# A linear-attention kernel with two MLPs: narrower key loads, and another order in the first half of step 0

**Profile.** The page is one execution under the profiler, slowest core; times in us unless marked ns, Lnnn a source line. Parts: engine busy times, 40 slices in busy tenths (PEclk is TensorE's granted clock), DMA queues, the critical chain, the costliest instruction groups (busy, mean ns, idle before and its releaser), DMA issues.

```text
span 964.2 us, 23743 instructions
## 1 busy us (share of the span) xinstructions
PE 944.4 (98%) x10708; PEld 789.4 (82%) x10708; DVE 597.7 (62%) x905; ACT 304.2 (32%) x587; POOL 50.9 (5%) x38
## 2 busy tenths in 40 slices
PE   7999899999999999999999999999999999999998
PEld 5889888888888888888888888888888888888886
DVE  6787958755775686397448994544545445445443
ACT  5565353234233514423333321222122212112211
POOL 0000000000000000000006760000000000000000
PEclk7899999999999999999999999999999999999999
DMA  6952071043005202500005340010010010000000
GB/s 193 267 169 56 4 217 43 4 142 85 35 22 152 88 3 61 167 35 2 3 1 196 97 132 1 1 66 0 1 66 1 29 38 0 33 1 1 33 1 33
DMA packets 18741, 59.76 MB, mean 62 GB/s; under 512 B 2416, under 2 KB 2672, under 8 KB 18640
## 3 DMA queue, kind: packets, MB, share of 16 engines
q1 hardware_dynamic: 18640, 58.25, 19.8%
HBM read 48.80 MB, written 9.44 MB: 60 GB/s over the span
## 4 chain that ended last, share of the span: by engine, by line
PE 83%; DVE 2%; ACT 1%; issue 1%; DVEq 0%
PE banks L1017 37%; PE banks L1002 37%; PE banks L881 4%; PE banks L948 1%; PE banks L932 1%; PE banks L907 1%; PE banks L894 1%; PE banks L960 1%; DVE S L681 0%; DVE S L683 0%; ACT Yt L473 0%; ACT KU L401 0%; DVE A L645 0%; ACT A L401 0%; DVE pos L749 0%
## 5 line engine op out<-in xcount | busy, mean ns | idle before, releaser
L1017 PE MATMUL banks<-gh,wsp 128*128 128x512 f32 (+1 forms) x1248 | 397.7, 376 | 0.9 <-DVE y2T L791 0.9
L1017 PEld LDWEIGHTS banks<-gh,wsp 128*128 128x128 f32 x1248 | 230.3, 188 | 43.5 <-DVE gl L760 1.1
L1017 PE MATMUL banks<-gl,wsp 128*128 128x512 f32 (+1 forms) x624 | 232.7, 373 | 0.0
L765 DVE SCALAR_TENSOR_TENSOR pos<-pos,banks 128x512 f32<-128x512 f32 x96 | 66.0, 688 | 175.2 <-ACT pos L523 175.2
L523 ACT ACTIVATE pos<-banks,three 128x512 f32<-128x512 f32 x96 | 66.3, 691 | 283.9 <-PE banks L1002 283.9
L1002 PE MATMUL banks<-xh_even,wsp 128*128 128x512 f32 (+1 forms) x672 | 153.7, 364 | 0.1
L749 DVE SCALAR_TENSOR_TENSOR pos<-neg,minus_slopes,pos 128x512 f32<-128x512 f32 (+1 forms) x112 | 86.3, 770 | 105.0 <-ACT pos L514 105.0
L1002 PE MATMUL banks<-xh_odd,wsp 128*128 128x512 f32 x576 | 148.2, 392 | 0.0
L1017 PEld LDWEIGHTS banks<-gl,wsp 128*128 128x128 f32 x624 | 117.5, 188 | 19.7
L1002 PEld LDWEIGHTS banks<-xh_even,wsp 128*128 128x128 f32 x672 | 114.0, 188 | 20.4 <-ACT xh_even L479 0.8
L1002 PEld LDWEIGHTS banks<-xh_odd,wsp 128*128 128x128 f32 x576 | 106.9, 188 | 22.3
(11 more groups left out here) (70 smaller groups left out, 650.4 us busy)
## 6 DMA issues: line engine op xcount, KB each, us to landing
stage<-in_w_dram SPq DMA_DIRECT2D x32, 384.0 KB, 3.2
K<-in_k_dram SPq DMA_DIRECT2D x12, 448.0 KB, 3.8
R<-in_r_dram SPq DMA_DIRECT2D x12, 448.0 KB, 7.0
W<-in_w_dram SPq DMA_DIRECT2D x12, 448.0 KB, 4.9
KU<-in_k_dram SPq DMA_DIRECT2D x11, 448.0 KB, 4.2
A<-in_r_dram SPq DMA_DIRECT2D x11, 448.0 KB, 5.9
V<-in_v_dram SPq DMA_DIRECT2D x12, 384.0 KB, 7.0
xin<-x_dram SPq DMA_DIRECT2D x6, 768.0 KB, 5.9
```

Of the source, the lines that this page charges most:

```text
L765: nc.vector.scalar_tensor_tensor(out=pos[:, j], in0=pos[:, j], scalar=6.0, in1=psum[i % HR], op0=ALU.min, op1=ALU.mult).then_inc(g_ready, 1)
L1017: last = nc.tensor.matmul(psum[YBANK + window][:, 0:n], w_[a][:, window * 128:(window + 1) * 128], g_[b], start=(f == 0 and j == 0), stop= ...
```

**Timings so far.**

| | us |
|---|---|
| median of 3 runs | 968.74 |
| lowest, highest | 966.53, 969.35 |
| the profiled execution | 966.17 |
| its span in the profile | 964.2 |
| PE busy in it | 944.4 |
| PE loading the stationary operand (beside its products) | 789.4 |
| DVE busy | 597.7 |
| ACT busy | 304.2 |
| POOL busy | 50.9 |

**Task.**

```python
for t in range(S):                      # S = 768
    cur = einsum('bhd,bhe->bhde', u[None] * k[t], v[t])
    y[t] = einsum('bhd,bhde->bhe', r[t], state + cur)
    state = w[t][..., None] * state + einsum('bhd,bhe->bhde', k[t], v[t])
# x: [3072, 384] from y
h = x @ w_in;  g = maximum(h, 0) + alpha * minimum(h, 0);  x = g @ w_out     # d_ff = 2048
h = x @ w_in2; g = h * clip(h + 3, 0, 6) / 6;              out = g @ w_out2
```

**Patch.**

1. `level_scores`: the number of key columns loaded becomes 64 - 2^l for every level from 1 on, outside step 0's first half (before: for levels 4 and 5 alone). Levels 1, 2, 3 load 62, 60 and 56 columns.
2. `outer`: outside step 0's first half the products of a = 0 load 48 columns instead of 64; those of a = 1 loaded 48 already.
3. Step 0's first half: SP issues w ahead of r. DVE starts with K times u, K by the decay and the join of decays, and takes R after it; ACT keeps K ahead of its work on R.
4. The masks of level 4 stand ahead of the copies of level 5. These copies are split: block 0 on DVE, block 1 on ACT (ahead of the split of weight tile 2). The dummy product ahead of the results has 256 columns instead of 512.

```diff
-    IDLE = (1792, 0, 0, 0, 0, 0, 512, 0, 0, 0, 384)
+    IDLE = (1792, 0, 0, 0, 0, 0, 256, 0, 0, 0, 384)
...
                 load_k(0, 0)
+                load_w(0, 0)
                 load_r(0, 0)
-                load_w(0, 0)
...
+                def low_first(x):
+                    act.wait_ge(scored, scored_at(0, LV - 1, 0))
+                    act.wait_ge(masked, masked_at(0, LV - 2, 0))
+                    at = pair_banks(0, x)[0]
+                    src = banks[TB:TB + 32, at * 512:(at + 2) * 512].rearrange("p (a c) -> p a c", a=2)[:, :, 0:8 * 32]
+                    nc.scalar.copy(A[TB:TB + 32, 0:8, :, 32:64].rearrange("p q a j -> p a q j"),
+                                   src.rearrange("p a (q j) -> p a q j", q=8)).then_inc(low_copied, 2)
...
-                first_plain()
-                for l in range(LV):
-                    keep(l)
+                first_plain(0)
+                keep_k(0)
+                first_plain(1)
+                keep_r(0)
+                for l in range(1, LV):
+                    keep_k(l)
+                    if l < LV - 1:
+                        keep_r(l)
                     if l in (2, 4):
                         split_hi(l // 2 - 1)
+                low_first(FIRST[LV - 1])
                 split_hi(2)
...
                 def low_first(x):
                     dve.wait_ge(scored, scored_at(0, LV - 1, 0))
-                    dve.wait_ge(masked, masked_at(0, LV - 3, 0))
+                    dve.wait_ge(masked, masked_at(0, LV - 2, 0))
                     at = pair_banks(0, x)[0]
-                    for b in range(2):
-                        rows = slice(TB * b, TB * b + 32)
...
-                first_u()
-                next_level(0, 0, (0,))
+                first_u(0)
+                next_k(0, 0, (0,))
+                next_w(0, 0, (0,))
+                first_u(1)
+                next_r(0, 0, (0,))
...
                 mask(0, FIRST[LV - 3])
+                dve.wait_ge(masked, masked_at(0, LV - 3, 0))
+                mask(0, FIRST[LV - 2])
                 low_first(FIRST[LV - 1])
-                dve.wait_ge(low_copied, low_at(0, LV - 1, 0))
-                mask(0, FIRST[LV - 2])
...
-                    rows = TB - (1 << l) if l >= LV - (1 if is_first(c, gs) else 2) else TB
+                    rows = TB if l == 0 or is_first(c, gs) and l < LV - 1 else TB - (1 << l)
...
-                            rows = D if a else HB
+                            rows = D if a or c or g else HB
```

More of the change, by code:

```diff
@@ L416, in split_hi, with first_plain, keep_k @@
                                    stage1[:, e].rearrange("p (a c) -> p a c", a=2)).then_inc(hi_ready, 1)
[L418 to L425, removed]
+                def first_plain(i):
+                    x, to, par, loaded = ((K, KU, 0, loaded_k), (R, RU, 1, loaded_r))[i]
+                    src, dst = (columns(y, (0,)).rearrange("p (n e) -> p n e", e=2)[:, :, par] for y in (x, to))
+                    act.wait_ge(loaded[0], 16)
+                    nc.scalar.copy(dst, src).then_inc(first_copied, 1)
+                def keep_k(l):
                     if l:
@@ L432, in keep, with keep_r @@
                     nc.scalar.copy(halves(k_of[(l + 1) % 2], l)[1], halves(k_of[l % 2], l)[1]).then_inc(k_kept, 1)
-                    if l == LV - 1:
-                        return
+                def keep_r(l):
                     if l:
@@ L645, in mask_first, with first_u @@
                         nc.vector.tensor_tensor(A[:, 8 * g:8 * g + 8, a, :], src, mask, ALU.mult).then_inc(masked, 1)
-                def first_u():
+                def first_u(i):
                     by = u_col[0:PP].unsqueeze(2).unsqueeze(1).to_broadcast([PP, 2, NQ, TB])
[L650 to L654, removed]
+                    x, to, par, loaded = ((K, KU, 1, loaded_k), (R, RU, 0, loaded_r))[i]
+                    src, dst = (columns(y, (0,)).rearrange("p (b q i e) -> p b q i e", b=2, q=NQ, e=2)[:, :, :, :, par]
+                                for y in (x, to))
+                    dve.wait_ge(loaded[0], 16)
+                    nc.vector.tensor_tensor(dst, src, by, ALU.mult).then_inc(first_ready, 1)
                 def second_state(x):
@@ L694, in low_first @@
                     dve.wait_ge(scored, scored_at(0, LV - 1, 0))
-                    dve.wait_ge(masked, masked_at(0, LV - 3, 0))
+                    dve.wait_ge(masked, masked_at(0, LV - 2, 0))
                     at = pair_banks(0, x)[0]
-                    for b in range(2):
-                        rows = slice(TB * b, TB * b + 32)
-                        src = banks[rows, at * 512:(at + 2) * 512].rearrange("p (a c) -> p a c", a=2)[:, :, 0:8 * 32]
-                        nc.vector.tensor_copy(A[rows, 0:8, :, 32:64].rearrange("p q a j -> p a q j"),
-                                              src.rearrange("p a (q j) -> p a q j", q=8)).then_inc(low_copied, 2)
+                    src = banks[0:32, at * 512:(at + 2) * 512].rearrange("p (a c) -> p a c", a=2)[:, :, 0:8 * 32]
+                    nc.vector.tensor_copy(A[0:32, 0:8, :, 32:64].rearrange("p q a j -> p a q j"),
+                                          src.rearrange("p a (q j) -> p a q j", q=8)).then_inc(low_copied, 2)
                 def copy_second(x):
```

**Effect.** About level: a run takes 0.22% less time than it did.

| | before, us | after, us |
|---|---|---|
| median of 20 runs each | 966.95 | 964.69 |
| lowest, highest | 965.99, 969.35 | 961.44, 968.74 |
| the profiled execution (its span) | 966.17 (964.2) | 967.16 (965.2) |

The ratio is 0.9978 with a 95% interval of 0.9967 to 0.9988: some 2.1 us faster (1.2 to 3.2), less than the 2.9 us that were called a clear difference, and less than half of the 4.8 forecast. The time is inside the range, partly by luck: the range is wide, and before itself came out at 966.95, under the 967.7 from which the forecast counted. The kernel also scatters more: 7.3 us from lowest to highest, before 3.4. The profiled execution is among the longer ones of the changed kernel, longer than the profiled one of before. One trace shows both what the change saves and what takes it back, but a single execution is not the median.

The account below looks back on a forecast made before the run. TensorE (PE), busy 944.4 of 964.2 us, was taken to bound the kernel. Start 1.1 plus loads 3.7 made 4.8 us less, counted from the mean 967.7 to 962.9, say 963; range 959.0 to 966.8.

Parts of the forecast that it names:

- The loads: Level and outer products: fewer key columns shorten PE's stream by 3.7 us after the part lost to waits.
- The straight line over columns: Level products, levels 1 to 3: 0.027 us saved per column and block of 128 records, 2.07 us in all.
- the larger of a pair sets the pace: Outer products: the wider load times a mixed pair, so 48 columns everywhere save 0.22 us a block, 2.2 us.
- the share given back in the first third: Up to 130 us: half of the loads' 1.2 us there, 0.6 us, is lost to PE's waits.
- the start's 1.1 us: Before the first MLP tile: 2.1 us earlier, less 1.0 lost at half clock speed; 1.1 us gained, bounds 0 and 2.5.
- DVE is bound by its own order: Step 0's first half, loading w first: level 4 starts at 17.0 instead of 17.78 us, gaining 0.75 us.
- Copies and masks: Around level 5: masks in DVE's idle time, copies side by side; results 1.05 instead of 2.41 us after it, 1.36 gained.
- The clock's return: Around the first MLP tile: full clock again at 30.6 us as before, so 1.0 of the start's 2.1 us is lost.
- rival A: Start: the clock comes back before the first MLP tile; total gain 6.1 us, 961.6 us; chance 12%.
- C: Rival: the start gives nothing (longer level 5 break or late level 0), the loads 3.7 us; 964.0 us; chance 12%.
- D: Rival, levels 1 to 3: tiles with 62, 60 or 56 columns overlap worse; 4.0 us slower, 971.7 us; chance 5%.
- B: Rival: column counts move in steps of 16, so the levels give nothing; 3.1 us less, 964.6 us; chance 15%.

Follow-up runs that it names:

- e1: Kernel before with only the narrower key loads (parts 1 and 2), start as before; 964.18 us, ratio 0.9970 to the kernel before.
- e8: Kernel before plus two 768 KB memory-to-memory transfers that nothing reads, issued at about 28 us; 967.70 us, ratio 1.0000.
- e2: Changed kernel with key loads as wide as before, so only the new start (parts 3 and 4); 967.46 us, ratio 1.0008 to the kernel before.
- e3: Changed kernel, but ScalarE makes its level 5 copy ahead of the split of weight tile 1; 964.65 us, ratio 0.9980 to the kernel before.
- e10: New start with wide key loads, and step 1's transfers issued three weight tiles later; 965.22 us, ratio 0.9972 to the kernel before.
- e6: Kernel before with step 1's first-half transfers issued three weight tiles later; 966.54 us, ratio 0.9990 to the kernel before.
- e9: Changed kernel with ScalarE's level 5 copy ahead of tile 1's split and step 1's transfers three weight tiles later; 960.34 us, ratio 0.9928 to the kernel before.

**Why the prediction was right or wrong.**

- **The loads: right, per block and per step.** The straight line over columns and the rule that the larger of a pair sets the pace both held (2.01, 1.96, 1.85 and 0.94 us; 0.80 of 0.82 us a step). The sum was mis-sized by the share given back in the first third: 0.6 us of 1.2 was assumed. Of 1.4 us due at step 2, 0.7 are missing in the changed kernel's profile, 1.4 in e1's, and some 0.7 in the means over all profiles. The premise that a gain can be lost only up to 130 us was not read from a row either (the earlier trace rows have nothing between 130 and 250 us): from 130 to 150 us PE is idle 1.1 us before and 2.0 in e8. Measured 2.9 us, forecast 3.7, which is within the interval. In the aside on loads without overlap, 9.7 us should read 8.2 (14 columns x 128 records x 5.5 blocks x 0.83 ns); nothing hangs on it.
- **The failed step: the start's 1.1 us.** Measured alone (e2) it was 0.8 us lost (0.4 won to 1.9 lost). Two things failed. In the changed kernel's own profile no gain came out of the start at all (next two points). And where one did, in e2 and e3, it did not last: the sentence that VectorE is level with PE from 40 to 50 us, but "a shift of both survives", is wrong for these kernels. I looked for engines that could take up the shift, and for transfers that could come late, and read the break of 1.52 us in that very stretch in no row; the break in level 5 I did read, but only as a length that might move. Nor did the sum have a term for a second fall of the clock. The profiles show where the shift went: in e3, of 2.9 us won at the first MLP tile, 2.0 went into the breaks and 1.3 into the fall of the clock; in e2, of 1.1 us, 1.5 went into the first tiles at 1.2 GHz and 1.4 into the later fall. With step 1's transfers out of the way the same start is 3.5 us better (e10 against e2), and worth 1.7 us by the centres (e10 against e6).
- **w ahead of r, "DVE is bound by its own order, so level 4 starts at 17.0".** Wrong in the profile: 17.86. The transfer of r landed at 9.21 us, half a microsecond later than the slot of w before, level 0 ran wholly at 1.2 GHz, and the end of level 1 held VectorE's keys for level 3 by 0.27 us, where I had counted on 0.3 us of cover. I had priced the slow level 0, but not together with the later landing.
- **Copies and masks: half right.** VectorE's part went as forecast, and ScalarE's copy takes 0.58 us, well under the 1.0 us that would matter. But I named what stands behind this copy, and not what stands ahead of it: the split of tile 1, whose transfer is asked for once level 2 is done. In the changed kernel's profile it cost 1.83 us; in e3, without it, the results followed 1.08 us after level 5 (forecast 1.05).
- **The clock's return.** It was full again at 29.0 us in the changed kernel, at 28.8 us in e1 and at 30.6 before, though e1's start is that of before. Over all twelve profiles it is 24.4 us (e3) to 33.0 (e2), and e2 and the changed kernel have the same start. So the moment moves from one execution to the next, and neither "at 30.6 as before" nor rival A was a sound reading of one trace. The runs here don't tell whether transposes count for the clock, the rule of the Trainium skill (TensorE: Matmul & The Clock Gate, Part 4: PE-mode transpose) that the forecast names.
- **Rivals.** C came nearest (the start gives nothing, the loads do), though at 3.7 us it is high too. Of its two reasons the late level 0 did come through; the break in level 5 was shorter and not longer, and the wait for tile 1 and the break in the second half it does not name. D fell with the block times, B too.
- **The spread.** The profile of before had no fall of the clock near 45 us; of the seven profiles with the break five have one. The changed kernel's executions scatter over 7.3 us, and a forecast from one trace cannot be better than that.

**What to carry to other kernels.**

Time won early in a program is won only if nothing later takes it back: a transfer that doesn't move with it, or a clock that falls behind a break. Before such a gain is counted, look at the stretches behind it for idle time of the bounding engine that the profile puts down to no one, and at the DMA share and the instruction queue there; a transfer that nobody needs for 30 us may be standing in the way of PE's own instructions. Moving it can move the break to the next full stretch, so look there again. When a wait moves onto another engine, list what stands ahead of it there as well as what stands behind.

**What the runs showed of the hardware.**

- A break of 1.3 to 2.9 us at one fixed record of a dense run of small products, in all seven profiles with the DMA engines full ahead of it (share 0.95 to 1.1), and in none of the five with room (0.00 to 0.29 in the 2 us in which the product begins). That it is the refill of instructions is the likely reading, and not shown directly. For it stand the 16 KB packet of the instruction queue that is over 1.4 to 1.8 us before each of these breaks ends, the distances between the breaks (253 and 508 records), and the new break that came at 63 to 66 us in four of five kernels when the transfers were moved there. A refill that costs this much is more than the "mostly hidden" of the Trainium skill (Runtime: NRT & Kernel Launch, Instruction fetch mechanics).
- After the break in level 1 the granted clock fell to 1.2 GHz in five of seven profiles, with breaks from 1.31 to 2.85 us, and not in two with 1.52 and 1.57. Without a break it never fell there. It also fell once behind a break of 0.90 us (e9, at 63.5 us) and once behind one of 0.66 us (e3, at 72.2 us). A fall of 3.4 us cost 1.3 to 1.4 us up to level 5, one of 6.8 us 2.4.
- With w ahead of r the break in level 5 of the first half was 0 to 1.19 us in six profiles, with r ahead 1.19 to 4.20 in six. The weight tiles behind level 0's scores are asked for later in the first order, which fits the same cause, but was not tested by itself.
